# The second dense layer's 128-row passes made as pairs of 64-row passes on the two row halves

### What is the reference?

```python
def _moe2_ref(x, domain_probs, w1, w2):
    p = domain_probs / (domain_probs.sum(-1, keepdims=True) + 1e-09)
    out = np.zeros((N, D), dtype=np.float32)      # N 2304, D 512
    for e in range(E):                            # E 4
        h = np.maximum(x @ w1[e], 0.0)            # 512 -> 1024
        out += p[:, e:e + 1] * (h @ w2[e])        # 1024 -> 512
    return out
```

### What does the change do?

Every pass of `down_half` becomes two of 64 rows each, one on the low and one on the high half of the array's rows, into different banks: while the low half works for bank t, the high half works for bank (t + 2) % 3. Nine low and nine high passes make a step as before nine full ones did; three low and three high of them are a run. Each half counts its runs (`s_lo_run`, `s_hi_run`), and each waits for the other's count before it writes a bank that the other wrote last. `last_half` is as before.

```diff
+RUNS = 3 * KF
...
+            def row_half(half, n, t, c, i, first, final_pass):
+
+                rs, f = half_of(c), n // 2 + n % 2 * (KF // 2)
+                ts = slice(half * CH + t * P, half * CH + (t + 1) * P)
+                h, w = ((h2h, dn_h), (h2h, dn_l), (h2l, dn_h))[i]
+                return pe.matmul(sum_bank[half][t], h[rs, f, ts], w2_block(w, f)[rs, :], start=first and i == 0, stop=final_pass and i == 2)
...
                     for t in range(3):
-                        ts = slice(half * CH + t * P, half * CH + (t + 1) * P)
-                        to = sum_bank[half][t]
-                        pe.matmul(to, h2h[:, f, ts], w2_block(dn_h, f), start=n == 0, stop=False)
-                        pe.matmul(to, h2h[:, f, ts], w2_block(dn_l, f), start=False, stop=False)
-                        last = pe.matmul(to, h2l[:, f, ts], w2_block(dn_h, f), start=False, stop=n == KF - 1)
-                        if n == KF - 1:
-                            last.then_inc(s_o, 1)
+                        run = RUNS * (2 * q + half) + 3 * n + t
+                        ends = n == KF - 1
+                        if n > 0 or t == 2:
+                            wait(pe, s_hi_run, run - 1)
+                        for i in range(3):
+                            low = row_half(half, n, t, 0, i, n == 0 and t < 2, ends and t == 2)
+                            if i == 0 and n + t > 0:
+                                wait(pe, s_lo_run, run)
+                            high = row_half(half, n, (t + 2) % 3, 1, i, n == 0 and t == 0, ends and t > 0)
+                        low.then_inc(s_lo_run, 1)
+                        high.then_inc(s_hi_run, 1)
...
-                    dve.wait_ge(s_o, 3 * i + t + 1)
+                    if i == 2 * E2 * NW - 1:
+                        dve.wait_ge(s_o, t + 1)
+                    elif t == 2:
+                        dve.wait_ge(s_lo_run, RUNS * i + RUNS)
+                    else:
+                        dve.wait_ge(s_hi_run, RUNS * i + RUNS - 1 + t)
```

More of the change, by code:

```diff
@@ L480, in build @@
         s_w2h, s_w2l = sem("s_w2h"), sem("s_w2l")
+        s_lo_run, s_hi_run = sem("s_lo_run"), sem("s_hi_run")
         s_o, s_acc, s_out, s_fix = sem("s_o"), sem("s_acc"), sem("s_out"), sem("s_fix")
@@ L643, in fetch @@
                 up_part(e, A22, 1, 1, s_a22)
-                wait(sp, s_o, 6 * q)
+                wait(sp, s_lo_run, 2 * RUNS * q)
+                wait(sp, s_hi_run, 2 * RUNS * q)
                 down_parts(e)
@@ L2189, in _ @@
             for c in range(2):
-                dve.wait_ge(s_o, 3 * (2 * E2 * NW - 1) + 3 + c)
+                dve.wait_ge(s_o, 3 + c)
                 acc, part = rows[:, WT - 1, c * DM // 2:(c + 1) * DM // 2], (acc_bank[2], bank_a[0])[c][:, 0:DM // 2]
```

### Where does the old version spend its time?

The page is one execution under the profiler, slowest core; times in us unless marked ns, Lnnn a source line. Parts: engine busy times, 40 slices in busy tenths (PEclk is TensorE's granted clock), DMA queues, the critical chain, the costliest instruction groups (busy, mean ns, idle before and its releaser), DMA issues.

```text
span 1356.5 us, 29982 instructions
## 1 busy us (share of the span) xinstructions
PE 1341.8 (99%) x11024; PEld 1176.8 (87%) x11024; DVE 978.7 (72%) x1483; ACT 690.9 (51%) x1273; POOL 181.7 (13%) x330
## 2 busy tenths in 40 slices
PE   8999999999999999999999999999999999999999
PEld 6777777778888888899899898989898989989897
DVE  7888888857778777898584848766675788484662
ACT  6888888846666666563241416233232444142330
POOL 3222222213222122511000000200000020000000
PEclk9999999989999999999999999999999999999999
DMA  4333333129988899913111121413121231112111
GB/s 99 77 73 72 72 72 72 36 58 343 313 285 274 274 308 298 313 60 129 62 63 63 62 78 63 156 47 110 41 98 62 78 109 63 62 63 77 46 63 47
DMA packets 170311, 160.70 MB, mean 118 GB/s; under 512 B 89824, under 2 KB 122944, under 8 KB 170240
## 3 DMA queue, kind: packets, MB, share of 16 engines
q1 hardware_dynamic: 163216, 140.65, 32.9%
q0 software_dynamic: 5824, 18.83, 3.9%
q10 hardware_dynamic: 1200, 0.26, 0.1%
HBM read 143.58 MB, written 16.12 MB: 118 GB/s over the span
## 4 chain that ended last, share of the span: by engine, by line
PE 95%; DVE 3%; ACT 1%; issue 1%; DVEq 0%; ACTq 0%
PE front L1315 6%; PE front L1314 6%; PE back L885 6%; PE front L1313 6%; PE back L1243 6%; PE back L1245 6%; PE back L1244 6%; PE front L1183 3%; PE front L1184 3%; PE front L1185 3%; PE back L1314 3%; PE back L1315 3%; PE back L1313 3%; PE front L912 3%; PE front L1245 2%; PE front L1243 2%
## 5 line engine op out<-in xcount | busy, mean ns | idle before, releaser
L1243 PE MATMUL back<-x2h,w1h 128*128 128x384 f32 x480 | 160.7, 335 | 0.2 <-DVE two L2083 0.2
L1245 PE MATMUL back<-x2h,w1l 128*128 128x384 f32 x480 | 160.5, 334 | 0.0
L1244 PE MATMUL back<-x2l,w1h 128*128 128x384 f32 x480 | 160.4, 334 | 0.0
L1315 PE MATMUL front<-dn_h,h2l 128*128 128x512 f32 x368 | 143.6, 390 | 0.0
L1314 PE MATMUL front<-dn_l,h2h 128*128 128x512 f32 x368 | 143.4, 390 | 0.0
L1313 PE MATMUL front<-dn_h,h2h 128*128 128x512 f32 x368 | 143.3, 390 | 0.0
L1642 ACT COPY one<-front 128x384 f32<-128x384 f32 x48 | 22.6, 472 | 206.8 <-PE front L1245 206.8
L840 POOL DMA_INDIRECT out<-rows,out_i x15 | 20.0, 1332 | 697.8 <-DVE rows L2075 696.0
L885 PE MATMUL back<-vv,pt 128*64 128x65 f32 x2860 | 100.8, 224 | 0.1
L1958 DVE TENSOR_TENSOR w1l<-w1r,w1h 128x1024 fp32r<-128x1024 f32 x84 | 97.5, 1217 | 0.0
L1577 ACT CAST w1h<-w1r 128x1024 fp32r<-128x1024 f32 x84 | 82.2, 1046 | 27.0 <-DVE w1r L1948 27.0
(11 more groups left out here) (321 smaller groups left out, 3693.7 us busy)
## 6 DMA issues: line engine op xcount, KB each, us to landing
early<-in_moe_w SPq DMA_DIRECT2D x64, 512.0 KB, 5.7
ring<-in_moe_w SPq DMA_DIRECT2D x64, 512.0 KB, 6.2
w1r<-in_moe_w SPq DMA_DIRECT2D x48, 512.0 KB, 3.6
dn_r<-in_moe_w SPq DMA_DIRECT2D x48, 512.0 KB, 5.2
tokens_x<-x_nat SPq DMA_DIRECT2D x16, 288.0 KB, 4.4
vv<-in_v SPq DMA_DIRECT2D x32, 128.0 KB, 2.3
raw<-in_k SPq DMA_DIRECT2D x30, 128.0 KB, 2.7
raw<-in_q SPq DMA_DIRECT2D x30, 128.0 KB, 2.5
```

What stands on the lines that cost most here:

```text
L1243: pe.matmul(to[:, 0:CH], w1h[:, w, kk, fs], x2h[:, x, kk, :], start=start and kk == 0, stop=False, skip_group_check=not start)
L1244: pe.matmul(to[:, 0:CH], w1h[:, w, kk, fs], x2l[:, x, kk, :], start=False, stop=False, skip_group_check=not start)
L1245: last = pe.matmul(to[:, 0:CH], w1l[:, w, kk, fs], x2h[:, x, kk, :], start=False, stop=kk == 1, skip_group_check=not start)
L1315: last = pe.matmul(to, h2l[:, f, ts], w2_block(dn_h, f), start=False, stop=n == KF - 1)
```

### How fast was the old version?

| | before |
|---|---|
| time, median of 3 | 1358.53 us |
| profiled execution: time, span | 1358.27 us, 1356.5 us |
| PE busy in the span | 1341.8 us (99%) |
| DVE busy | 978.7 us (72%) |
| ACT busy | 690.9 us (51%) |
| 631 to 1356 us: PE busy of 725 us | 722.89 us, granted clock 1.00 |
| 631 to 1356 us: DVE busy, ACT busy | 473.06 us, 242.59 us |
| shares of the chain of waits: PE, DVE | 95%, 3% |

### What happened to the run time?

Change in run time: +7.2%.

| | before | after |
|---|---|---|
| time, median | 1358.74 us (4 runs) | 1457.45 us (4 runs, 1455.52 to 1459.23) |
| ratio, 95% interval | | 1.0719 (1.0702 to 1.0735) |
| profiled execution: time, span | 1358.27, 1356.5 us | 1459.23, 1457.5 us |

The change makes the kernel slower by 98.7 us, 7.2%. I forecast slower, at 1387 us between 1345 and 1432: the sign held, the size did not.

A forecast was written before the change was run, and what follows sets the result against it. TensorE was taken as the chain in the last stage's second dense layer; waiting for itself adds 0.05 us x 552 runs, 28 us, to 1358.74 us, giving 1387 us, 8 times in 10 between 1345 and 1432.

The forecast's parts named there:

- the return from a pass to the pair that waits for it: Second dense layer, TensorE waiting for itself: from the start of the last low pass to the released high pass, some 0.51 us.
- The halves run side by side, the work isn't doubled: Second dense layer: two 64-row passes on different row halves start 0.01 us apart, so splitting passes doesn't double the work.
- The most to win is the gap of 0.013 us between passes, 22 us: Second dense layer: the idle 0.013 us between 512-column passes, over 1656 passes, is the largest possible gain, 22 us.
- The first high pass of a run is held until the last low pass has landed, and the second low pass can't go before it: At each run's start, the high pass awaits the bank the low half finished; issue order holds the second low pass too.
- 0.51 us of return, a period of 0.73 us, 0.05 us more than before, 28 us: Each run of the second dense layer takes 0.213 + 0.51 + 0.01 us against 0.68; over 552 runs, 28 us more.
- The high half's own wait has a whole run to land and costs nothing: Second dense layer: the high half's own wait has a whole run for its count to land, so it costs nothing.

### Why the size was wrong where the direction was right

The second dense layer's 128-row passes were made as pairs of 64-row passes whose halves write the same three banks in turn. The kernel became slower, 1358.7 to 1457.4 us. The main cause is that TensorE waits for its own last pass before nearly every one of the 552 turns (a turn, the run of the change, is three pairs on one choice of banks; about 515 are held up). With the halves in banks of their own in the second half of each round (a kernel that leaves part of the sum out), a turn took 0.680 us there, as before the change, against 0.80 to 0.88 us with the shared banks, and the kernel fell to 1416.9 us; with the same passes but far fewer hand-overs it fell to 1394.3 us. The step of the prediction that failed is its one cost, the return from a pass to the pair that waits for it: put at 0.51 us, which made 28 us in all, it was 0.57 us and made 59 us. Three terms of 39 us together were put at nothing.

- "The halves run side by side, the work isn't doubled": right. The two passes of a pair start within 0.03 us of each other, and undisturbed pairs follow each other at 0.227 us, the distance of the full passes before.
- "The most to win is the gap of 0.013 us between passes, 22 us": wrong, there was nothing to win. Pairs without any wait kept 0.227 us (0.680 us for three), not the 0.213 us of their 512 columns. The gap between passes stayed as it was with the full array.
- "The first high pass of a run is held until the last low pass has landed, and the second low pass can't go before it": right, and it is the mechanism. The Trainium skill (TensorE: Matmul & The Clock Gate, The mechanism) has it that matmuls on different tiles start and end in program order; the trace agrees, since the second low pass of a run, whose bank and rows were free, starts within 0.01 us of the held high pass and not before it. The same wait put between full passes, three by three, gave 1537.0 us, with a return of 0.58 us: it belongs to waiting for oneself and not to row halves.
- "0.51 us of return, a period of 0.73 us, 0.05 us more than before, 28 us": this is the term that was mis-sized. A turn whose waits are on constants took 0.794 us (with the loop written out; 0.80 in the change). The return, from the start of the last pass to the free running of the pair that waited for it, was 0.57 us: from the end of the pass to the weight load that waited for it 0.07 us instead of the 0.04 us that VectorE needs, and the released pair held up the next by 0.10 us where I had put 0.08 from attention, for loading weights. The other distance in the period was 0.227 and not 0.213 us, for the gap is not hidden. Together these few hundredths more than doubled the difference of 0.05 us a turn: 515 turns x 0.114 us are 59 us, not 28.
- Left out of the sum: in TensorE's own loop, half of the rounds, the count waited for stands in a register, and the kernel's helper adds a second wait beside it; the wait for the count is then an instruction of its own (51 ns) ahead of the weight load. Such turns took 0.88 us. With the loop written out the kernel took 1434.9 us, 22.6 us less, while the same edit on the kernel before changed nothing (ratio 1.0003). Which of the two, the register or the second wait, has the cost was not tested.
- Also left out: going into and out of 64-row work costs 0.2 us each way, 26 blocks, 10 us. A form in which hardly a turn waits any more (0.680 us a turn) still took 1377.4 us.
- Also left out: the halves run one pass apart behind the first wait, so that each of the 26 blocks ends with a lone high pass of 0.227 us, 6 us.
- "The high half's own wait has a whole run to land and costs nothing": right in kind. Waits for a count of a pass that started 0.91 us earlier cost nothing in the kernel before (1358.8 us).
- 59 + 23 + 10 + 6 us are 98 of the 98.7 us. The first and the last two are counts times distances read from traces, and the kernels' times themselves are compared to within 2 or 3 us, so the last few us of this fit are luck.

The range ended at 1432 us. That is room for a return longer by 0.08 us a turn, which holds the 0.06 us that were missing, but none beside it for terms outside that one; these are 39 us together.

### What carries over to other kernels?

TensorE waiting for its own last pass of 512 columns had to let it end, then be told of it and load weights anew, 0.57 us here, and the other half's passes behind the wait stood with it. The wait cost nothing where the pass waited for had started 0.91 us earlier, and still about 0.02 us a turn where the held pass started 0.56 us after it. So put the wait later or hand over more rarely before trying anything finer. Splitting passes that already use all rows didn't raise the rate (0.680 us for three, either way), and each switch between the two shapes cost 0.2 us. Look also at what a wait in a loop turns into: here a second wait that was always fulfilled had taken the weight load, and the one that mattered stood before it. Asking for that second wait once, ahead of the loop, is the next thing to try; it wasn't run. When a difference of 0.05 us per turn decides and is made of two numbers ten times its size, the range must be set by the errors of those numbers times the count.

### What did the runs show of the hardware that was not expected?

- A wait of TensorE written by the helper in a loop (a register's value, and a second wait beside it) costs 0.05 to 0.08 us more than a lone one on a constant when it is the last thing waited for (runs of 1.08 against 1.03 us with full passes, 0.88 against 0.80 us with pairs), and nothing when the count is long there (252 of them, ratio 0.9997).
- Two row halves that each stream 512 columns side by side hold 0.227 us per pair, in step or 0.1 us apart in time: the 0.013 us between passes are not hidden.
- A switch between 128-row and 64-row passes takes 0.2 us, half before the first new pass and half behind it.
